# Attention, an MLP and a soft MoE in one kernel: scores in 32-row blocks on four partition groups, transposes on VectorE, exponentials of both heads in one tick

## The diff under test

A head pair's queries are laid out so that partitions 0 to 31 and 32 to 63 hold the first 32 queries of a block of 64 against its even and its odd 32-key groups, and 64 to 127 the other 32 queries. No masked score is computed, so the matmuls that masked (`veil`) are gone. A query's keys now lie on two partition groups: VectorE takes the minimum of the negated maxima over both (`own`, `other`, `shift`), and TensorE adds the two row sums by one small matmul with `twin`. VectorE's 32x32 transposes take the place of TensorE's and of the copies from PSUM. Phases hold 2, 5 and 2 query blocks. The prologue has 8 phases in 11 ticks, and the other 40 phases stand at 8 per unit; scores, maxima and both heads' exponentials are in tick SC, total, inverse and normalising in SC + 1, the turning in SC + 2 and the product with V in SC + 3. Q and K are loaded in 24 visits instead of 16, and two quarters of the experts' second weights are loaded earlier (not shown below).

```diff
+        BLOCKS = [(5, 8), (0, 1, 2, 3, 4), (6, 7)]
+        STEP = [3, 1, 1]
+        ROW = [2, 4, 2]
+        COL = [[32 * sum(b + 1 for b in bs[:n]) for n in range(len(bs))] for bs in BLOCKS]
+        keys_of = lambda b: 32 * (b + 1)
...
+        VISITS = [(p, (0, 1)) for p in range(4)]
+        VISITS += [(p, (2,)) for p in range(4)] + [(p, (1,)) for p in range(4, 8)]
+        VISITS += [(p, (0, 2)) for p in range(4, 8)]
+        VISITS += [(p, (0, 1)) for p in range(8, 12)]
+        VISITS += [(p, (2,)) for p in range(8, 12)] + [(p, (1,)) for p in range(12, 16)]
+        VISITS += [(p, (0, 2)) for p in range(12, 16)]
+        PHASE = [(w, p, r) for w, (p, rs_) in enumerate(VISITS) for r in rs_]
...
+
+        PRO_PHASES = 8
+        M0 = PRO_PHASES + 3
         LAG = 2
         MLP_STEPS = UNITS * FF
         TICKS = M0 + 2 * (MLP_STEPS + LAG)
         first_tick = lambda i: M0 + 2 * i
         second_tick = lambda i: M0 + 2 * (i + LAG) + 1
...
-        SC, TU, PV = [], [], []
+        SC = []
         for a in range(PHASES):
-            if a < PRO_PHASES:
...
-            else:
-                SC.append(M0 + 58 + (a - 2 * PRO_PHASES) * 8 // 3)
-            TU.append(SC[a] + (2 if a < PRO_PHASES else 3))
-            PV.append(TU[a] + (1 if a < PRO_PHASES else 2))
...
+            u, k = divmod(a - PRO_PHASES, 8)
+            SC.append(a if a < PRO_PHASES else M0 + 2 * FF * u - 2 + 15 * k // 4)
...
-        inverse_at = {SC[a] + 1: a for a in range(PHASES)}
+        total_at = {SC[a] + 1: a for a in range(PHASES)}
+        turn_at = {SC[a] + 2: a for a in range(PHASES)}
+        PV = [SC[a] + 3 for a in range(PHASES)]
         pv_at = {PV[a]: a for a in range(PHASES)}
-        fills_at = {}
+        exps_at = {}
         for a in range(PHASES):
...
+            for hd in range(2):
+                exps_at.setdefault(SC[a], []).append((a, hd))
+        scale_at = {max(SC[FIRST_OF[w - 1]], 0): w for w in range(1, len(VISITS))}
...
+            batch, c = divmod(p, DC)
+            rb, bs = S * (batch % 2), BLOCKS[r]
+            blocks = x[:, c, rb:rb + S].rearrange("p (b h n) -> p h b n", h=2, n=32)
+            return blocks[:, :, bs[0]:bs[-1] + 1:STEP[r], :]
+
+        def pv_part(b0, r):
+            return bank[:, b0:b0 + 2, 0:32 * len(BLOCKS[r])].rearrange("p h (b n) -> p h b n", n=32)
...
             def scores(a):
-                p, r = divmod(a, 3)
-                if r == 0:
...
+                if a == FIRST_OF[w]:
+                    pe.wait_ge(s_scaled, w + 1)
...
+                sb = qk_sb[w % N_QK]
+                for n, b in enumerate(BLOCKS[r]):
+                    for group in range(4):
+                        half, odd = divmod(group, 2)
+                        for hd in range(2):
+                            rows, c0 = slice(64 * hd, 64 * hd + 64), COL[r][n]
+                            to = bank[32 * group:32 * group + 32, bank_of["scores", a, hd], c0:c0 + keys_of(b)]
+                            keys = sb[rows, 1, 0:64 * (b + 1)].rearrange("p (j a n) -> p j a n", a=2, n=32)
+                            query = sb[rows, 0, 64 * b + 32 * half:64 * b + 32 * half + 32]
+                            mm = pe.matmul(to.rearrange("p (j n) -> p j n", n=32), query, keys[:, :, odd, :],
+                                           start=True, stop=True, skip_group_check=True)
+                mm.then_inc(s_scores, 1)
+
...
+            def totals(a):
+
+                nb = len(BLOCKS[PHASE[a][2]])
+                pe.wait_ge(s_exp, ALL_EXPED(a))
...
+                pe.matmul(bank[:, bank_of["total", a], 0:2 * nb].rearrange("p (h n) -> p h n", h=2), twin[:],
+                          rsum[:, a % 2, :, 0:nb], start=True, stop=True).then_inc(s_total, 1)
...
             def times_v(a):
-                p, r = divmod(a, 3)
...
+                b0, nb = bank_of["pv", a], len(BLOCKS[r])
...
+                pe.wait_ge(s_pt, MOVED[a])
...
-                steps = len(PV_OF[r][0])
-                for n in range(steps):
...
+                top = BLOCKS[r][-1]
+                for j in range(top + 1):
+                    n0 = sum(b < j for b in BLOCKS[r])
+                    src = slice(32 * (ROW[r] * j + n0), 32 * (ROW[r] * j + nb))
+                    for half in range(2):
+                        rows = slice(64 * half, 64 * half + 64)
+                        for hd in range(2):
+                            mm = pe.matmul(bank[64 * hd:64 * hd + 64, b0 + half, 32 * n0:32 * nb],
+                                           v_sb[w % N_V][rows, j, hd, :], prob_t[a % 2][rows, hd, src],
+                                           start=(j == 0), stop=(j == top), skip_group_check=True)
                 mm.then_inc(s_pv, 1)
...
+                if t in scores_at:
                     scores(scores_at[t])
-                for a, i in fills_at.get(t, []):
-                    transposes(a, i)
-                if t >= M0 and t in scores_at:
-                    scores(scores_at[t])
+                if t in total_at:
+                    totals(total_at[t])
                 if t in pv_at:
                     times_v(pv_at[t])
...
-            def exps(a):
...
+            def exps(a, hd):
+                r = PHASE[a][2]
+                act.wait_ge(s_shift, SHIFTED(a))
+                if a >= 2 and hd == 0:
+                    act.wait_ge(s_pt, MOVED[a - 2])
+                    act.wait_ge(s_total, TOTAL(a - 2))
+                for n, b in enumerate(BLOCKS[r]):
+                    c0, c1 = COL[r][n], COL[r][n] + keys_of(b)
+                    act.activation(prob[a % 2][:, hd, c0:c1], bank[:, bank_of["scores", a, hd], c0:c1], ACT.Exp,
+                                   bias=shift[:, a % 2, hd, n:n + 1], scale=1.0,
+                                   accum_out=rsum[:, a % 2, hd, n:n + 1]).then_inc(s_exp, 1)
...
         def dve_program():
             def maxima(a):
-                r = a % 3
+
+                r, s = PHASE[a][2], a % 2
+                nb, b0 = len(BLOCKS[r]), bank_of["scores", a, 0]
                 dve.wait_ge(s_scores, SCORED(a))
+                for n, b in enumerate(BLOCKS[r]):
+                    dve.tensor_reduce(own[:, s, :, n], bank[:, b0:b0 + 2, COL[r][n]:COL[r][n] + keys_of(b)], AX.X,
+                                      ALU.max, negate=True).then_inc(s_own, 1)
+                dve.wait_ge(s_own, OWN[a])
+                for g in range(4):
+                    src = own[32 * (g ^ 1):32 * (g ^ 1) + 32, s, :, 0:nb]
+                    dve.tensor_tensor(other[32 * g:32 * g + 32, s, :, 0:nb], src, src, ALU.min).then_inc(s_other, 1)
+                dve.wait_ge(s_other, OTHER(a))
                 if a >= 2:
-                    dve.wait_ge(s_exp, EXPED(a - 2, 1))
-                for g in range(2):
-                    for hd, t, c in GROUPS[r][g]:
-                        n, q0 = STAT[r][hd, t], score_col(a, g, c)
-                        dve.tensor_reduce(stats[:, a % 2, n:n + 1], flat[:, q0:q0 + keys_of(t)], AX.X, ALU.max,
-                                          negate=True).then_inc(s_max, 1)
+                    dve.wait_ge(s_exp, ALL_EXPED(a - 2))
+                dve.tensor_tensor(shift[:, s, :, 0:nb], own[:, s, :, 0:nb], other[:, s, :, 0:nb],
+                                  ALU.min).then_inc(s_shift, 1)
 
             def inverses(a):
-                b, n = a % 2, len(STAT[a % 3])
-                dve.wait_ge(s_exp, EXPED(a, 1))
+                s, nb = a % 2, len(BLOCKS[PHASE[a][2]])
+                dve.wait_ge(s_total, TOTAL(a))
                 if a >= 2:
...
+                dve.tensor_scalar(inv[:, s, :, 0:nb],
+                                  bank[:, bank_of["total", a], 0:2 * nb].rearrange("p (h n) -> p h n", h=2), 1e-9, None,
+                                  ALU.add).then_inc(s_inv, 1)
...
-                dve.reciprocal(inv[:, b, 0:n], inv[:, b, 0:n]).then_inc(s_inv, 1)
...
+                dve.reciprocal(inv[:, s, :, 0:nb], inv[:, s, :, 0:nb]).then_inc(s_inv, 1)
+
+            def turn(a):
...
+                dve.wait_ge(s_norm, ALL_NORMED(a))
                 if a >= 2:
                     dve.wait_ge(s_pv, PV_DONE(a - 2))
-                dve.tensor_copy(prob_t[a % 2][:, BANK * i:BANK * i + w], bank[:, b, 0:w]).then_inc(s_pt_v, 1)
+                for n, b in enumerate(BLOCKS[r]):
+                    src = prob[s][:, :, COL[r][n]:COL[r][n] + keys_of(b)].rearrange("p h (j n) -> p h j n", n=32)
+                    dst = prob_t[s][:].rearrange("p h (j n) -> p h j n", n=32)
+                    dve.transpose(dst[:, :, n:n + ROW[r] * b + 1:ROW[r], :], src).then_inc(s_pt, 1)
...
-                for a, i_ in fills_at.get(t, []):
-                    if BY_DVE(i_):
-                        copy_fill(a, i_)
+                if t in total_at:
+                    inverses(total_at[t])
                 if t in pv_at:
                     split_x(pv_at[t])
                 if t in evacuate_at:
```

(126 more changed lines are left out.)

256 lines of the change are left out of this document (77 added, 179 removed).

## The computation

```python
# attention: q, k, v of 4 batches x 8 heads x 576 x 64; a query sees the 64-key blocks up to its own
scores = scale * np.matmul(q, k.transpose(0, 1, 3, 2))
mask = block_i >= block_j              # block = 64
scores = np.where(mask, scores, -1000000000.0)
scores = scores - np.max(scores, axis=-1, keepdims=True)
attn = np.exp(scores)
attn = attn / (np.sum(attn, axis=-1, keepdims=True) + 1e-09)
x = np.matmul(attn, v)                 # as 2304 x 512
# MLP, 2048 inner features
h = x @ w_in
g = np.where(h >= 1, h, np.where(h <= -1, 0.0, (h + 1) ** 2 / 4))
x = g @ w_out
# soft MoE: 8 experts of 4 slots
logits = x @ phi
d = softmax of logits over the tokens; slot_input = d.T @ x
slot_out[e] = np.maximum(slot_input[e] @ w1[e], 0.0) @ w2[e]
out = (softmax of logits over the slots) @ slot_out
```

## Baseline

| | |
|---|---|
| time, median of 3 runs | 709.77 us (708.45 to 710.73) |
| time of the profiled execution | 709.41 us |
| its span | 708.1 us |
| TensorE matmul busy | 652.5 us (92%), 4714 instructions |
| TensorE weight load busy | 518.8 us (73%) |
| VectorE busy | 344.9 us (49%), 742 instructions |
| ScalarE busy | 273.9 us (39%), 689 instructions |
| GpSimd busy | 136.3 us (19%), 217 instructions |
| share of TensorE in the chain that ended last | 75% |
| mean granted TensorE clock | 0.977 |

### Its profile

One profiled execution on the slowest core, in us unless ns is written; L12 is line 12 of the kernel. 1 busy time (PEld: TensorE's weight loads), 2 busy tenths in 40 slices (PEclk: granted clock), 3 DMA queues, 4 the chain that ended last, 5 costly groups with the idle time before them and its releaser, 6 DMA issues.

```text
span 708.1 us, 12319 instructions
## 1 busy us (share of the span) xinstructions
PE 652.5 (92%) x4714; PEld 518.8 (73%) x4714; DVE 344.9 (49%) x742; ACT 273.9 (39%) x689; POOL 136.3 (19%) x217
## 2 busy tenths in 40 slices
PE   5786889988999999999999999999999999996975
PEld 3565777877888888787888777888888988972322
DVE  4565665554444456455554556543443435334214
ACT  4566555533332245344443544432322232230103
POOL 2455555456000012211121121210000000000000
PEclk9999999998999999999999999999999999997997
DMA  7552214435813343113325202225723545689967
GB/s 276 180 181 61 93 42 159 140 106 183 281 34 118 120 151 138 35 68 103 111 71 218 77 1 78 77 103 178 297 80 139 198 179 185 256 311 395 382 254 267
DMA packets 30138, 112.01 MB, mean 158 GB/s; under 512 B 3968, under 2 KB 4992, under 8 KB 28800
## 3 DMA queue, kind: packets, MB, share of 16 engines
q1 hardware_dynamic: 30080, 111.23, 43.2%
HBM read 98.11 MB, written 13.11 MB: 157 GB/s over the span
## 4 chain that ended last, share of the span: by engine, by line
PE 75%; DVE 6%; ACT 5%; DMA 3%; issue 3%; SPq 2%; POOL 0%; DVEq 0%; ACTq 0%
PE banks L612 9%; PE banks L592 9%; PE banks L594 9%; PE banks L593 9%; PE banks L613 9%; PE banks L614 9%; PE banks L569 5%; PE banks L496 5%; PE banks L550 4%; ACT prob L804 2%; PE banks L683 2%; DMA w_sb<-w 2%; DVE stats L937 2%; DVE g_full L980 2%; PE banks L629 1%
## 5 line engine op out<-in xcount | busy, mean ns | idle before, releaser
L980 DVE SCALAR_TENSOR_TENSOR g_full<-g_a 128x384 f32<-128x384 f32 x96 | 67.7, 706 | 149.7 <-ACT g_a L845 149.6
L1165 POOL TENSOR_SCALAR prob<-prob,inv 128x384 f32<-128x384 f32 (+2 forms) x144 | 81.0, 580 | 301.4 <-DVE inv L947 301.4
L592 PE MATMUL banks<-x_hi,w_hi 128*128 128x384 f32 x384 | 135.8, 354 | 1.0 <-issue 1.0
L594 PE MATMUL banks<-x_hi,w_lo 128*128 128x384 f32 x384 | 130.0, 339 | 0.0
L593 PE MATMUL banks<-x_lo,w_hi 128*128 128x384 f32 x384 | 129.6, 337 | 0.0
L612 PE MATMUL banks<-w_hi,g_hi 128*128 128x512 f32 x288 | 118.1, 410 | 0.0
L845 ACT ACTIVATE g_a<-banks,small 128x384 f32<-128x384 f32 x96 | 55.9, 582 | 152.0 <-PE banks L594 151.8
L614 PE MATMUL banks<-w_hi,g_lo 128*128 128x512 f32 x288 | 113.9, 395 | 0.0
L613 PE MATMUL banks<-w_lo,g_hi 128*128 128x512 f32 x288 | 113.8, 395 | 0.0
L804 ACT ACTIVATE prob<-banks,stats 128x384 f32<-128x384 f32 (+2 forms) x144 | 77.7, 549 | 79.2 <-DVE stats L937 77.5
L937 DVE TENSOR_REDUCE stats<-banks 128x1 f32<-128x384 f32 (+2 forms) x144 | 66.0, 514 | 85.7 <-PE banks L505 64.7
(11 more groups left out here) (108 smaller groups left out, 633.1 us busy)
## 6 DMA issues: line engine op xcount, KB each, us to landing
w_lo<-w_scr SPq DMA_DIRECT2D x40, 512.0 KB, 3.2
w_hi<-w_scr SPq DMA_DIRECT2D x40, 512.0 KB, 4.2
w_sb<-w SPq DMA_DIRECT2D x10, 2048.0 KB, 9.2
w_sb<-w SPq DMA_DIRECT2D x22, 512.0 KB, 11.8
qk_sb<-qk SPq DMA_DIRECT2D x16, 576.0 KB, 4.5
w_raw<-w_mlp SPq DMA_DIRECT2D x16, 512.0 KB, 5.6
out<-o_sb SPq DMA_DIRECT2D x18, 256.0 KB, 3.0
v_sb<-v_main SPq DMA_DIRECT2D x16, 256.0 KB, 3.4
```

The lines of the kernel that those rows point to most:

```text
L592: pe.matmul(o, wh, xh, start=(c == 0), stop=False)
L594: mm = pe.matmul(o, wl, xh, start=False, stop=(c == DC - 1))
L980: dve.scalar_tensor_tensor(out=g, in0=w, scalar=0.5, in1=w, op0=ALU.min, op1=ALU.mult).then_inc(s_gv, 1)
L1165: pool.tensor_scalar(v, v, inv[:, b, n:n + 1], 1.0, ALU.mult, ALU.mult).then_inc(s_norm, 1)
```

## Timing with the edit

The edit cost 20.1% of the run time.

The changed kernel takes 852.35 us (851.18 to 858.92, 4 runs) against 710.25 us: 1.201 times the time before, 95% interval 1.194 to 1.209. It is 142 us slower. (710.25 us is the median of the kernel before over four runs.

The account below looks back on a forecast made before the run. From the first MLP step on, TensorE was taken to set the time, with a new wait at the total. 709.8 - 17 (matmuls saved) + 96 (waits) - 25 (swallowed) + 6 (prologue) = 770 us, range 712 to 812.

Parts of the forecast that it names:

- The total waits 2.4 us on average, 96 us over 40 phases: TensorE's total, one tick after the scores, waits for both heads' exponentials: 1.7 us, 3.7 in a third of the phases.
- Normalising and turning have two ticks, nearly enough: Between total and product with V: GpSimd's normalising takes 2 us in four operations, 3.4 in ten, then comes the turning.
- 25 us of today's waits are swallowed: On TensorE: some 25 us of today's short waits and idle starts vanish into the new waits, subtracted from the sum.
- A phase costs TensorE 2.1 us instead of 2.8, 17 us saved: MLP stretch: without transposes and veil matmuls, 40 phases cost TensorE 84 us against 101 for 36 before.
- The prologue takes 6 us more: Prologue: fewer phases, but each a longer loop over VectorE and GpSimd, adding 6 us.
- The forecast's way to the other side: Small tiles overlap fully: 1.6 us a phase, 37 saved; waits 48 us, swallowing 25: 696 us; faster had chance 0.17.

## Afterwards

### Why the prediction was right about the side and wrong about the size

The prediction said 770 us (712 to 812) and gave slower a chance of 0.80. The kernel is slower, but at 852 us against 710, 142 us instead of the 60 forecast, outside the range.

**The main cause.** A phase of attention is a chain over four engines, from the scores over maxima, exponentials, total, inverses, normalising and turning to the product with V: 9.9 us in a two-block phase of the trace (from 306.87 to 316.75 us). The kernel before put five ticks of TensorE's MLP work between scores and product; the changed kernel gives the chain three, which cover about 7 us; TensorE runs its program in order and stands idle for the rest, phase after phase. The number that shows it: with all the work kept and the product six ticks behind the scores instead of three (total at two, turning at four, and the total in its scores' bank, which alone changed nothing: 851.2 us), the kernel took 753.6 us. That is 99 of the 142 us. With four ticks (total at two, turning at three) it took 820.6 us.

**Where the missing 82 us are.** The forecast was the sum of 71 us of added idle time (96 of waits less 25 swallowed), 17 us of work saved on TensorE and 6 us in the prologue. Measured were 105 us of added idle time and 31 us of added busy time in the MLP stretch, 10.7 us in the prologue and 4 us less in the tail. So of the miss 48 us are TensorE's busy time in the stretch and 34 its idle time; the prologue's 5 us more and the tail's 4 us less nearly cancel.

**"The total waits 2.4 us on average, 96 us over 40 phases."** The mechanism was there, and the size somewhat smaller: in the MLP stretch the total waited 79.6 us, 65.4 for the exponentials and 14.2 for its bank. The place was too narrow: TensorE also waited 22.6 us at the product with V and 18.3 us ahead of side work, and its idle time in the stretch rose from 18 to 123 us. Without the total the kernel took 859.2 us, no less than with it, since the product with V waited 110.6 us instead of 22.6. What has to be covered is the whole chain, not its first piece.

**"Normalising and turning have two ticks, nearly enough."** Nearly, but not for nothing: without the normalising the kernel took 828.0 us, 24 us less, with the wait at the total unchanged at 65 us. This term was left out of the sum.

**"25 us of today's waits are swallowed."** TensorE's whole idle time in the MLP stretch before was 18 us, and the increase of 105 us stands on top of it. This step failed: it took away 25 us that were not there to be given.

**"A phase costs TensorE 2.1 us instead of 2.8, 17 us saved", and nothing for the clock.** This step failed most: TensorE's busy time in the MLP stretch rose from 556 to 587 us. The six lines of the MLP's own matmuls, the same work in every kernel, tell why. The first of them before and after (in sum the six took 741.2 us before, 787.0 in the changed kernel and 753.8 with six ticks):

```profile
L592 PE MATMUL banks<-x_hi,w_hi 128*128 128x384 f32 x384 | 135.8, 354 | 1.0 <-issue 1.0
```

```profile
L574 PE MATMUL banks<-x_hi,w_hi 128*128 128x384 f32 x384 | 144.0, 375 | 1.9 <-issue 1.1
```

So these matmuls, at a granted clock of 0.92 instead of 0.99 in the stretch, explain 46 us of rise, more than the 31 measured. The saving on attention's matmuls is what is left, an estimate of 15 us (46 less 31); with six ticks it is 17 us (13 us more in the six lines, 4 us less busy time in all). Both are near the 17 forecast, though rough, as matmuls overlap each other and such sums are longer than the busy time. As far as these estimates go, the saving came about; the slower matmuls, put at nothing, outweighed it.

In the timeline the first layer's matmuls follow one another at 0.32 us where the granted clock is 0.50 (from 297.6 to 300.9 us), and at 0.17 where it is 1.00 (from 301.0 to 306.8 us):

```profile
299.82 0.52 PE L575 MATMUL banks<-x_lo,w_hi 128*128 128x384 f32 x1
...
300.14 0.52 PE L576 MATMUL banks<-x_hi,w_lo 128*128 128x384 f32 x1
...
305.04 0.33 PE L576 MATMUL banks<-x_hi,w_lo 128*128 128x384 f32 x1
...
305.21 0.33 PE L574 MATMUL banks<-x_hi,w_hi 128*128 128x384 f32 x1
```

Just before the clock fell, TensorE had stood idle for 1.96 us at a total; it rose again while TensorE worked without a wait. The Trainium skill's page "TensorE: Matmul & The Clock Gate", section "The HAM clock gate", says that the array's clock is gated to 1.2 GHz by default and that activity releases it to 2.4 GHz; the trace agrees, with 0.32 us at half the clock against 0.17 at the full one. Idle time that the schedule adds is paid twice here, once as idle time, 105 us, and once as slower matmuls around it, about 46 us. That the one brings the other was tried: extra matmuls in the wait at the total raised the mean clock from 0.897 to 0.936 and brought the six lines from 787.0 to 752.6 us. They outlasted the wait, though, and the kernel took 867.9 us.

**"The prologue takes 6 us more."** It took 10.7 us more, with fewer phases in it (8 instead of 12), and the granted clock there fell from 1.00 to 0.74, with TensorE busy for 36 of its 73 us. The forecast's way to the other side, 696 us, left these 6 us out of its sum; it would be 702.

**The new layout on TensorE.** The page "TensorEngine Tiling (Array Packing)" of the Trainium skill, section "Key Properties", says that a change of the tiling mode drains TensorE. The trace fits it: in a phase read instruction by instruction, TensorE's weight loads stood idle for 0.25 us ahead of the scores and 0.41 us behind them, with nothing waited for that the profile shows. These are gaps between weight loads; the matmuls on either side of them overlap, so they are no part of the 123 us of idle time. No run here had the same phases without such changes.

**What the two parts of the change cost.** With total, turning and product one tick later the kernel took 820.6 us (32 us less); with the second head's exponentials one tick later as well, 791.3 us (29 us more given back). Together they give back 61 of the 142 us; the second part was not tried without the first.

**What stays.** At six ticks the kernel is still 42 us slower than before by the stages of the two traces (70 us instead of 62 in the prologue, 613 instead of 574 in the MLP stretch, 67 instead of 72 in the tail). The stretch's 39 us are 43 us more idle time, 27 us of it waits for the exponentials at the total, two ticks behind the scores. Later totals were not tried. Nor was the schedule with four ticks tried with the total in its scores' bank; there, TensorE waited 32.6 us at the total and 31.7 us at side work for banks that the products held. So how the 67 us between four and six ticks divide between the longer distance and the bank is not shown. In the two other schedules where the bank was moved by itself it was worth 1 and 3 us.

### What to carry to other kernels

On an engine that runs in order, lay out the time from the first to the last step of the helper chain and set it against the engine's own work between the two; a wait taken out of the middle comes up again at the next step. Add a term for the clock when a schedule adds idle time. Smaller or more parallel matmuls save little as long as the chain of the other engines around them isn't covered: here some 15 us were saved and 142 lost.

### What was not expected of the hardware

- The same matmuls of the MLP stretch kept TensorE busy 587 us at a mean granted clock of 0.92 and 552 us at 0.97. After a single wait of 1.96 us the granted clock was 0.50 from 297.6 to 300.9 us.
- VectorE's five tiny operations on 32 and 128 partitions take 155 ns and more each: from 309.28 to 310.20 us they hold the chain for 0.92 us, for operands of 4 columns; the prediction had put down 0.6 us.
- VectorE's standing wait for GpSimd looked like the fault (98.1 us); with 39.4 us of it left the kernel was 26 us slower.
